# Reordering the first loads of an attention and two-MLP kernel over two DMA queues

**Profile.** How to read it: one execution, slowest core, us unless ns; L and a number is a source line. 1 busy time by engine, 2 the same in 40 slices (tenths; PEclk the granted TensorE clock), 3 DMA queues, 4 the chain that set the end, 5 groups by cost and what they waited for, 6 DMA issues and landing times.

```text
span 594.7 us, 8972 instructions
## 1 busy us (share of the span) xinstructions
PE 581.2 (98%) x3024; PEld 484.5 (81%) x3024; DVE 381.7 (64%) x372; ACT 251.2 (42%) x419; POOL 328.2 (55%) x281
## 2 busy tenths in 40 slices
PE   5899999999999999999999999999999999999997
PEld 4799888888888888888888888888888888888885
DVE  4577453434453343454342899988898889898985
ACT  2445210111021101210112767767866766776664
POOL 2400599990000000068888679986677677767673
PEclk9799999999999999999999999999999999999999
DMA  9978433331000000013333000000100000100001
GB/s 187 168 171 167 130 106 106 105 106 35 0 0 0 0 0 0 0 53 94 100 93 105 32 19 0 1 1 1 71 0 0 0 0 0 72 0 1 1 2 71
DMA packets 63336, 29.70 MB, mean 50 GB/s; under 512 B 41296, under 2 KB 57680, under 8 KB 63312
## 3 DMA queue, kind: packets, MB, share of 16 engines
q1 hardware_dynamic: 60960, 29.38, 19.3%
q10 hardware_dynamic: 2352, 0.01, 0.2%
HBM read 26.24 MB, written 3.15 MB: 49 GB/s over the span
## 4 chain that ended last, share of the span: by engine, by line
PE 95%; DMA 2%; DVE 1%; SPq 1%; ACT 0%; issue 0%; POOL 0%; POOLq 0%; DVEq 0%
PE bank L776 42%; PE bank L715 15%; PE bank L718 15%; PE bank L719 15%; PE bank L698 2%; PE bank L664 2%; PE bank L653 2%; PE bank L690 2%; DMA vt<-in_v 1%; DMA raw_q<-in_q 1%; PE bank L678 1%; SPq L176 0%; DVE bank L539 0%; SPq L181 0%; POOL num L619 0%
## 5 line engine op out<-in xcount | busy, mean ns | idle before, releaser
L511 DVE RECIPROCAL bank<-bank 128x512 f32<-128x512 f32 x47 | 158.2, 3366 | 1.6
L589 POOL TENSOR_TENSOR w_low<-staged,zero 128x512 f32 x40 | 41.7, 1042 | 179.3 <-PE bank L776 125.9
L311 ACT ACTIVATE g_hi<-bank 128x512 fp32r<-128x512 f32 x48 | 28.8, 599 | 218.7 <-PE bank L776 215.6
L715 PE MATMUL bank<-x_hi,w_low 128*128 (+1 forms) x240 | 93.7, 390 | 0.3 <-DVE x_lo L418 0.3
L718 PE MATMUL bank<-x_lo,w_low 128*128 (+1 forms) x240 | 93.4, 389 | 0.0
L719 PE MATMUL bank<-x_hi,w_low 128*128 (+1 forms) x240 | 93.4, 389 | 0.0
L460 DVE TENSOR_TENSOR g_lo<-bank,g_hi 128x512 fp32r<-128x512 f32 x48 | 33.2, 692 | 89.2 <-ACT g_hi L311 89.2
L624 POOL TENSOR_TENSOR g_lo<-g,g_hi 128x512 fp32r<-128x512 f32 x47 | 60.7, 1292 | 35.4 <-ACT g_hi L311 35.4
L776 PE MATMUL bank<-g_hi,w_low 128*128 128x512 f32 x240 | 78.7, 389 | 0.0
L612 POOL TENSOR_TENSOR upper<-upper,hsq 128x512 f32<-128x512 f32 x48 | 62.1, 1294 | 29.5 <-ACT upper L343 29.2
L776 PE MATMUL bank<-w_low,g_hi 128*128 128x512 f32 x240 | 73.8, 389 | 0.0
(11 more groups left out here) (73 smaller groups left out, 1018.5 us busy)
## 6 DMA issues: line engine op xcount, KB each, us to landing
staged<-in_moe_w_in SPq DMA_DIRECT2D x32, 256.0 KB, 2.6
staged<-in_moe_w_out SPq DMA_DIRECT2D x32, 256.0 KB, 2.6
raw_q<-in_q SPq DMA_DIRECT2D x12, 256.0 KB, 4.2
raw_k<-in_k SPq DMA_DIRECT2D x12, 256.0 KB, 4.5
vt<-in_v SPq DMA_DIRECT2D x12, 256.0 KB, 3.1
out<-staged SPq DMA_DIRECT2D x12, 256.0 KB, 2.2
alpha_sb<-in_moe_alpha ACTq DMA_DIRECT2D x1, 8.0 KB, 4.3
token_decay<-in_decay SPq DMA_DIRECT2D x1, 8.0 KB, 1.6
```

The lines of the kernel that those rows point to most:

```text
L511: nc.vector.reciprocal(den[:, :], den[:, :]).then_inc(dve_t, 1)
L589: pool.tensor_tensor(hi, src, zero[:, :].unsqueeze(1).to_broadcast([P, 1, HB]), ALU.add).then_inc(w_hi_made, 1)
L715: mm = nc.tensor.matmul(ps, hi, xh, start=kc == 0, stop=False)
```

**Timings so far.**

| what | value |
|---|---|
| median of 3 runs | 595.29 us (594.94 to 596.13) |
| the profiled execution | 596.44 us |
| span of its profile | 594.7 us |
| mean granted TensorE clock | 0.994 |
| TensorE busy | 581.2 us, 98% of the span |
| TensorE's first matmul starts | 6.49 us |
| its wait for VectorE's first scaled q | 6.5 us |
| its wait for the load of v, unit 1 (longest of the rest) | 2.5 us |
| 16 key-value matmuls (line 678) of unit 1, of unit 3 | 1.12 us, 0.46 us |
| first operation that reads alpha (line 468) | starts at 72.20 us |

**Task.**

```python
gamma = 1.0 - 2.0 ** (-5.0 - np.arange(H))            # B, H, S, D = 2, 8, 768, 64
for t in range(S):
    state = gamma[None, :, None, None] * state + np.einsum('bhd,bhe->bhde', k[:, :, t], v[:, :, t])
    y[:, :, t] = scale * np.einsum('bhd,bhde->bhe', q[:, :, t], state)
x = y.transpose(0, 2, 1, 3).reshape(B * S, H * D)     # 1536 x 512
h = x @ w_in                                          # 512 x 2048
x = (np.maximum(h, 0.0) + alpha * np.minimum(h, 0.0)) @ w_out
h = x @ w2_in
P = a[0] + a[1] * h + a[2] * h**2 + a[3] * h**3
Q = 1.0 + np.abs(b[0]) * np.abs(h) + np.abs(b[1]) * h**2
return (P / (Q + 1e-06)) @ w2_out
```

**Modification.** Five edits. SyncE's first loads are now q of both units and then v of both; k of both goes out on ScalarE's queue. The first q and k of chunk 1 go ahead of the first weights. In the loop SyncE issues q and k of unit u + 2, then v of unit u (before: q and k of unit u + 1, then v of unit u; the semaphore value that a v load waits for is the same for each unit). The three constant loads leave ScalarE's queue and follow the last v on SyncE's. TensorE does ten 128 x 128 identity matmuls into a spare bank ahead of its first transposes, and the transposes of unit 1 go ahead of the key-value products of unit 0.

```diff
--- before.py
+++ after.py
@@ -32,6 +32,7 @@
 P = 128
 HIGH_BLOCKS = 6
 LAG = 3
+WARM = 10
 
 
 def build(nc, q, k, v, w1_in, w1_out, alpha, w2_in, w2_out, a, b, decay, out):
@@ -194,32 +195,40 @@
                              ).then_inc(w_loaded[slot + 1], 16)
 
             sp.dma_start(token_decay[:, :], decay[:, 0:2 * H]).then_inc(decay_loaded, 16)
-            load_qk(0, 0)
-            load_v(0, 0)
-            load_qk(0, 1)
+            for r in range(2):
+                sp.dma_start(raw_q[:, r, :].rearrange("p (h d) -> p h d", d=D),
+                             q[r, :, 0:P, :].rearrange("h s d -> s h d")).then_inc(q_loaded[r], 16)
+            for r in range(2):
+                load_v(0, r)
 
             sp.wait_ge(decay_loaded, 16)
             sp.dma_start(decay_step[:, :], decay[P - 1:P, 0:2 * H].to_broadcast([P, 2 * H])
                          ).then_inc(decay_loaded, 16)
+
+            def load_next_qk(c, r):
+                sp.wait_ge(scaled, 4 * c + (2 * r - 2))
+                load_qk(c, r)
+
+            def load_next_v(c, r):
+                sp.wait_ge(y_done, 2 * c + (r - 1))
+                load_v(c, r)
+
+            for r in range(2):
+                load_next_qk(1, r)
             for r in range(2):
                 load_in(w1_in, r, 2 * r)
                 load_out(w1_out, r, 2 * r)
-
-            def load_chunk(c, first=False):
-
+            with sp.Fori(2, CHUNKS) as c:
                 for r in range(2):
-
-                    sp.wait_ge(scaled, 4 * c + (2 * r - 2))
-                    load_qk(c, r)
-                    if not (first and r == 0):
-
-                        sp.wait_ge(y_done, 2 * c + (r - 2))
-                    load_v(c + (r - 1), 1 - r)
-            load_chunk(1, first=True)
-            with sp.Fori(2, CHUNKS) as c:
-                load_chunk(c)
-            sp.wait_ge(y_done, UNITS - 2)
-            load_v(CHUNKS - 1, 1)
+                    load_next_qk(c, r)
+                    load_next_v(c - 1, r)
+            for r in range(2):
+                load_next_v(CHUNKS - 1, r)
+
+            sp.dma_start(alpha_sb[:, :], alpha.rearrange("(f p) -> p f", p=P),
+                         allow_slow_non_contiguous=True).then_inc(consts_loaded, 16)
+            sp.dma_start(a_sb[:, :], a.unsqueeze(0).to_broadcast([P, 4])).then_inc(consts_loaded, 16)
+            sp.dma_start(b_sb[:, :], b.unsqueeze(0).to_broadcast([P, 2])).then_inc(consts_loaded, 16)
 
             def load_rest(w_in, w_out, first, last, base):
 
@@ -247,12 +256,9 @@
 
         @block.scalar
         def _(act):
-            act.dma_start(alpha_sb[:, :], alpha.rearrange("(f p) -> p f", p=P),
-                          allow_slow_non_contiguous=True).then_inc(consts_loaded, 16)
-            act.dma_start(a_sb[:, :], a.unsqueeze(0).to_broadcast([P, 4])
-                          ).then_inc(consts_loaded, 16)
-            act.dma_start(b_sb[:, :], b.unsqueeze(0).to_broadcast([P, 2])
-                          ).then_inc(consts_loaded, 16)
+            for r in range(2):
+                act.dma_start(raw_k[:, r, :].rearrange("p (h d) -> p h d", d=D),
+                              k[r, :, 0:P, :].rearrange("h s d -> s h d")).then_inc(k_loaded[r], 16)
 
             def evac_T(u, r):
 
@@ -720,10 +726,12 @@
                 last.then_inc(h_done, 1)
 
             pe.wait_ge(consts_made, 5)
+            for _ in range(WARM):
+                nc.tensor.matmul(h_ps[0][:, 0:P], ident[:, :], ident[:, :], start=True, stop=True)
             transposes(0, 0)
             scores(0, 0)
+            transposes(1, 1)
             key_values(0, 0, 0)
-            transposes(1, 1)
 
             def chunk(c):
```

**Outcome.** Slower: a run takes 0.73% more time than it did.

| | before | changed |
|---|---|---|
| median, measured together (4 runs each) | 595.12 us (593.55 to 596.13) | 599.48 us (598.99 to 600.02) |
| ratio, 95% interval | | 1.0073 (1.0055 to 1.0091) |
| span of the profile | 594.7 us | 598.3 us |

A forecast was written before the change was run, and what follows sets the result against it. Past the first units TensorE was taken to bound the kernel, at 4.50 us per attention unit. From 595.3 us, 2.7 saved at unit 2 and 1.8 added by late v in the loop gave 594.4 us, range 592.0 to 597.0.

The forecast's parts named there:

- v in the steady units: In the loop, v behind q and k lands 0.3 to 0.8 us late every second unit: 1.8 us added, from 1.2 to 3.2.
- the gain of 2.7 us at unit 2: Key-value step of unit 2 starts when its v lands, estimated at 21.8 us, against 24.51 before: 2.7 us saved.
- sentence on the other side: Strongest contrary case: v a full microsecond late each time, first gain shrunk to 1.5 us by a falling clock: 597.5 us.
- half until about 23 us: At the start of the kernel before, TensorE was taken to run at half clock until about 23 us.
- The constants: Constant loads, now behind the last v, land long before their use; no cost was put in the sum.
- The 2.5 us wait of unit 1: TensorE's idle 2.5 us for v of unit 1 goes, since v of both first units comes ahead of later loads.
- The microsecond taken for faster first loads: Without small constant packets and with two queues, v of unit 2 lands 1 us sooner: 21.8 us for 22.75.
- The ten identity matmuls: At the start they fill TensorE's idle time; the earlier clock helps only up to the load of v of unit 2.

**Why the prediction was wrong.**

594.4 us was predicted, 0.9 us less than before; 599.48 us was measured, 4.4 us more, outside the range of 592.0 to 597.0.

**The main cause of the measured time is the order of the loop.** It issues q and k of unit u + 2 ahead of v of unit u. Both are allowed out at nearly the same moment, v is needed within one unit and q and k are not, so v lands behind 512 KB that could have waited. That this order is the cause is shown from both sides. With the loop's order put back, and all else of the change left, the kernel took 594.77 us, 4.7 us less than changed and hardly less than before (ratio 0.9987, 0.9974 to 1.0). With the loop's order alone put into the kernel before, it took 600.83 us for 595.96, as much as the whole change, with 3.5 us lost from unit 3 to unit 9. In the starts of the units about half of the 4.7 us comes from v of unit 2 and half from the steady units.

**The term that was set too low: v in the steady units.** The prediction said that v would land 0.3 to 0.8 us late in every second unit, and took 1.8 us for eight units. The trace shows TensorE idle for 0.49 to 0.66 us each second unit, but 2.5 us lost from unit 3 to unit 9, because a late unit takes 0.72 to 0.84 us longer and not only its idle time. The mechanism was right and the size 0.7 us short.

**The step that failed: the gain of 2.7 us at unit 2, carried to the end.** The prediction let the earlier start be worth what it is at the key-value step of unit 2. There the lead was 2.0 us (22.34 us for 24.35), against 2.7 taken: v of that unit landed at 22.2 us and not at 21.8, with an issue that took 3.34 us behind the backlog, and 24.51 was the chain's start where the timeline has 24.35. That is a small miss. The large one is what came next: the lead at one step was carried to the end as if the work behind it took the same time. In the wait of 4.14 us the granted clock fell from 1.00 to 0.50, unit 2 took 6.93 us for 4.49, and by unit 3 the kernel was 0.43 us behind. So the term was 3.1 us wrong. With that wait filled with 16 identity matmuls the clock stayed at 1.00, unit 3 started at 27.09 us for 29.27, and the kernel took 597.78 us. The prediction had the falling clock in its sentence on the other side, as a loss of about a microsecond on the first gain; it took all of it.

The kernel before could have shown this. The prediction read its clock as half until about 23 us. In fact the outputs of unit 0 ran at full speed at 14.17 us (1.09 us for 16 matmuls, as in the steady units), the clock fell in the 2.53 us wait for v of unit 1, and stayed at half until 24 us, which cost about 2 us in unit 1. The change moved the wait to unit 2 and made it longer, and the price moved with it. The gain that was left without the loop's order is seen with that order put back: there units 3 and 9 both start 2.0 us sooner than before (26.81 us for 28.84, 53.79 for 55.82).

**The constants.** The prediction said that they land long before their use, and they do. It overlooked that they hold the queue: SyncE spends 3.1 us on them (63.88 to 66.95 us) and the third pair of weights goes out behind them, so that TensorE waits for split weights and reaches the second product 0.66 us later still. With the constants moved to ScalarE's queue in the last units the 0.66 us went from the trace, but the time was 599.84 us, so this share of the total is not shown.

**What held.** The 2.5 us wait of unit 1 went, and unit 1 started 3.84 us sooner. The microsecond taken for faster first loads was about right: by 12 us the changed kernel had moved 2.2 MB for 1.9 MB, an estimate from 184 and 159 GB/s over that stretch. The ten identity matmuls were rightly priced at nothing while a load decides: without them the changed kernel took 599.99 us, and with them alone the kernel before took 595.80 us for 595.38.

Summed up in starts: 2.0 us ahead at unit 2, 2.4 us given back by the clock in unit 2, 2.5 us lost from unit 3 to 9 by the order of the loads, 0.7 us by the constants. That is the 3.6 us between the spans. The medians differ by 0.8 us more, because the profiled execution of the kernel before lies 1.3 us over its median and that of the changed kernel 0.5 us over its own.

With v ahead in the loop, the first weights one pair each behind q and k of units 6 and 7, the constants in ScalarE's queue late, and the first mask ahead of the decay tables, the kernel took 590.50 us, ratio to before 0.9916 (0.9901 to 0.9931). There the ten matmuls are worth 2.3 us: without them it took 592.79 us.

**What to carry to other kernels.**

In one queue, put first the load that is needed first, not the one whose buffer comes free first: where two waits are fulfilled at nearly the same moment, the order in the program decides which load lands late. An earlier start is worth what the next late load leaves of it, and moving a backlog (weights, constants) only moves the wait, so follow each one to the next load behind it. Give a lead its price only behind the next wait, with the clock that TensorE has when it comes out of it.

**What the runs showed of the hardware.**

- The clock fell after waits that look alike, and not always. After 1.99 us without matmuls it stayed at 1.00 (unit 2, with the first weights moved behind v of unit 3: 4.55 us to unit 3), after 1.92 us in the same run it fell (unit 4: 6.14 us), and after 2.35 us with the loop's order put back it fell too, while after 2.25 us it stayed (unit 4, with v ahead in the loop and the weights and constants later). So these waits give no length from which on it falls. The fall can come after the wait has ended: with the loop's order put back TensorE worked again from 20.66 us, the stretch from 20 to 22 us still shows 1.00, and the next 0.53. The Trainium skill, "TensorE: Matmul & The Clock Gate", section "What's actually happening", says that the number of slow matmuls of one kernel varies from run to run; these traces agree in so far as equal waits had unequal ends.
- Issuing into a queue with a backlog can hold the engine that issues. The issue of a 256 KB load of v took 0.37 us with the queue empty and 3.34 us at 15.75 us of the changed kernel, behind four weight loads, q and k; with the loop's order put back it went out at 14.84 us, right behind the weights, and took 0.39 us. The issue of one 2 KB constant load took 1.07 us on ScalarE in the kernel before and 4.41 us behind the loads of k, and delayed the work behind it.
- Two queues moved the first loads no faster than one, once they ran. From 6 to 12 us the kernel before moved 221 GB/s and the changed one 216. The Trainium skill, "DMA: Bandwidth & Descriptors", section "Issuing engines are not separate DMA queues", says that loads of all engines run on the same DMA engines and that only issue time is saved; the trace agrees for this stretch.
- The small constant loads cost more than their bytes. From 2 to 4 us, with them at the head of ScalarE's queue, the kernel before moved 55 GB/s, and the changed kernel, without them, 220. Put behind the first k loads, they left that stretch at 211 GB/s and brought the one from 6 to 12 us down from 216 to 167.
- The granted clock of a stretch is not to be trusted ahead of its first change. The kernel before shows 1.00 from 6 to 12 us, and its first scores take 2.08 us there, for 1.16 us in the steady units and in the changed kernel's first unit, where the record is 1.00 as well.
